# Scatters split, loads reordered and weight sums moved in an attention and two-MoE kernel

### What is the reference?

```python
B, H, S, D = 4, 8, 576, 64                    # attention, window 128, a slope for each head
scores = scale * q @ k.T                      # masked to 0 <= rel < 128, bias -slope * |rel|
attn = softmax(scores);  x = attn @ v         # x: 2304 tokens x 512

logits = x @ w_gate;  expert_idx = argmax(logits)      # first mixture: 8 experts, 512 -> 1024 -> 512
for e in range(8):
    out[mask_e] = gate_w * (relu(x[mask_e] @ w1[e]) @ w2[e])

p = domain_probs / sum(domain_probs)                   # second mixture: 4 experts, all tokens
for e in range(4):
    out += p[:, e:e+1] * (relu(x @ w1[e]) @ w2[e])
```

### What does the change do?

It has four parts.

1. SyncE issues q, k and v_t of pair 1 ahead of v of pair 0. ScalarE casts k of pair 1 before its first `soften` and q right behind it.
2. `scatter` takes a part of the blocks. Of batch elements 0 and 1 three blocks are scattered behind the split of pair 7 (11) and two behind the split of pair 8 (12).
3. ScalarE's loop ends one tile earlier; the six `load_y` come then, and the tile `total - 3` is written out behind them.
4. GpSimd makes the four sums of unit 1 right behind the sums of x of the first group and writes them to the other half of `raw`, which unit 0 has left. ScalarE casts them right behind the blocks. `load_unit(2)` waits for the split of these sums.

```diff
-        SCATTER_AFTER = {2 * PAIRS - 1: 0, 3 * PAIRS - 1: 1}
+        SCATTER_AFTER = {2 * PAIRS - 1: (0, 0, 3), 2 * PAIRS: (0, 3, QT), 3 * PAIRS - 1: (1, 0, 3), 3 * PAIRS: (1, 3, QT)}
...
-            load_v(0, 0)
             load_qk(1, 1)
             load_vt(1, 1)
+            load_v(0, 0)
             load_v(1, 1)
...
                 if u < 2:
                     sp.wait_ge(split_done, E1 * CHUNKS - 1 + u)
+                elif u == 2:
+                    sp.wait_ge(w1_ready, 2)
                 else:
                     sp.wait_ge(w2_ready, u - 1)
...
-            def scatter(b):
+            def scatter(b, first=0, end=QT):
...
-                for r in range(b * QT, (b + 1) * QT):
+                for r in range(b * QT + first, b * QT + end):
...
+            def w1_sums_apart():
+
+                a21, a11, a12, a22 = w1_parts(1)
+                s3, s2, s4, s1 = w1_parts(0)
+                pool.wait_ge(raw_in[1], raw_loads(1))
+                pool.wait_ge(w2_ready, 1)
+                g.tensor_tensor(s1, a21, a22, ALU.add).then_inc(w_sums, 1)
+                g.tensor_tensor(s3, a11, a21, ALU.subtract).then_inc(w_sums, 1)
+                pool.wait_ge(w_sums, SUMS + 1)
+                g.tensor_tensor(s2, s1, a11, ALU.subtract).then_inc(w_sums, 1)
+                pool.wait_ge(w_sums, SUMS + 3)
+                g.tensor_tensor(s4, a12, s2, ALU.subtract).then_inc(w_sums, 1)
...
             pool.wait_ge(x0_sums, 2)
             g.tensor_tensor(t4, b21, t2, ALU.subtract).then_inc(x0_sums, 1)
+            w1_sums_apart()
...
             cast(0, 0, 1, first_q)
+            for a_, h in SPLIT_AT[0]:
+                cast(1, a_, h, second_hi)
...
-            with act.Fori(EARLY, total - 2) as i:
+            with act.Fori(EARLY, total - 3) as i:
                 tile(i, True, True)
...
             for r in range(YG):
                 load_y(r)
+            tile(total - 3, True, True)
             tile(total - 2, True, False, (0, 1))
...
             w1_blocks_high(1)
+            w1_sums_high(1)
             copy_first(0)
             store_y(total - 1)
-            w1_sums_high(1)
```

More of the change, by code:

```diff
@@ L603, in _ @@
                 if n in SCATTER_AFTER:
-                    scatter(SCATTER_AFTER[n])
+                    scatter(*SCATTER_AFTER[n])
             scatter(B - 2)
@@ L682, in w1_sums, with sums_at @@
                     g.tensor_tensor(to, x, y, op).then_inc(w_sums, 1)
+            def w1_sums_apart():
[9 more added lines that the diff above has]
+                g.tensor_tensor(s4, a12, s2, ALU.subtract).then_inc(w_sums, 1)
+            def sums_at(u):
+                return 0 if u == 1 else u % 2
             def w1_sums_low(u):
-                g.tensor_tensor(Ul[u % 2][:, 3:7].rearrange("p o x -> p (o x)"), raw[:, u % 2, 0:4 * KC * P],
+                g.tensor_tensor(Ul[u % 2][:, 3:7].rearrange("p o x -> p (o x)"), raw[:, sums_at(u), 0:4 * KC * P],
                                 Uh[u % 2][:, 3:7].rearrange("p o x -> p (o x)").bitcast(F32),
@@ L757, in _ @@
                     w1_blocks_low(u + 2)
-                    w1_sums(u + 2)
+                    if u >= 0:
+                        w1_sums(u + 2)
                     pool.wait_ge(ws_hi, u + 2)
@@ L825, in _ @@
                     soften(j)
-                if j < 2:
-                    for a_, h in SPLIT_AT[j]:
+                if j == 0:
+                    for a_, h in SPLIT_AT[1]:
                         cast(1, a_, h, second_hi)
@@ L949, in w1_sums_high @@
             def w1_sums_high(u):
-                act.wait_ge(w_sums, SUMS * (u + 1))
-                a.copy(Uh[u % 2][:, 3:7].rearrange("p o x -> p (o x)"), raw[:, u % 2, 0:4 * KC * P]).then_inc(ws_hi, 1)
+                act.wait_ge(w_sums, SUMS * (u + 1) - (u == 1))
+                a.copy(Uh[u % 2][:, 3:7].rearrange("p o x -> p (o x)"),
+                       raw[:, 0 if u == 1 else u % 2, 0:4 * KC * P]).then_inc(ws_hi, 1)
             def copy_first(u):
```

### What did one profiled run look like?

The page is one execution under the profiler, slowest core; times in us unless marked ns, Lnnn a source line. Parts: engine busy times, 40 slices in busy tenths (PEclk is TensorE's granted clock), DMA queues, the critical chain, the costliest instruction groups (busy, mean ns, idle before and its releaser), DMA issues.

```text
span 1251.2 us, 19065 instructions
## 1 busy us (share of the span) xinstructions
PE 1216.4 (97%) x6506; PEld 1070.0 (86%) x6507; DVE 728.0 (58%) x1591; ACT 422.7 (34%) x770; POOL 792.8 (63%) x523
## 2 busy tenths in 40 slices
PE   7999997999999988999999999999999999999997
PEld 6888886888888877999999999999999999999996
DVE  6787686422222215666666666666666666666664
ACT  5655551111111124333333333333333333333330
POOL 4565675656666636556856867568668676666662
PEclk9999999999999988999999999999999999999999
DMA  8567736888878831222222123222211222212111
GB/s 295 179 248 257 278 135 236 305 303 315 298 254 323 307 108 30 74 76 76 76 76 68 68 93 110 77 76 76 76 68 68 77 102 74 68 68 68 68 35 50
DMA packets 46055, 176.41 MB, mean 141 GB/s; under 512 B 9376, under 2 KB 15648, under 8 KB 29600
## 3 DMA queue, kind: packets, MB, share of 16 engines
q1 hardware_dynamic: 28672, 119.70, 27.5%
q0 software_dynamic: 7520, 43.07, 9.2%
q10 hardware_dynamic: 9792, 12.69, 3.1%
HBM read 157.77 MB, written 17.76 MB: 140 GB/s over the span
## 4 chain that ended last, share of the span: by engine, by line
PE 91%; DVE 3%; POOL 2%; DMA 1%; issue 1%; ACT 1%; ACTq 0%; POOLq 0%; DVEq 0%
PE ps L1683 32%; PE ps L1626 28%; PE ps L1550 10%; PE ps L1536 9%; PE ps L1459 5%; PE ps L1442 2%; PE ps L1430 1%; PE ps L1561 1%; PE ps L1431 1%; PE ps L1473 1%; PE ps L1491 1%; POOL k_lo L537 1%; POOL qk_split L545 1%; DVE qk_split L1033 1%; DVE scores_probs L1071 1%
## 5 line engine op out<-in xcount | busy, mean ns | idle before, releaser
L1385 DVE SCALAR_TENSOR_TENSOR out_sums<-ps,share_token,out_sums 128x512 f32<-128x512 f32 x270 | 202.5, 750 | 134.7 <-PE ps L1683 133.6
L1626 PE MATMUL ps<-x_hi,w_hi 128*128 128x384 f32 x672 | 225.5, 335 | 3.5 <-POOL w_lo L685 3.5
L1683 PE MATMUL ps<-w_hi,h_hi 128*128 128x512 f32 x576 | 226.7, 394 | 0.0
L1683 PE MATMUL ps<-w_hi,h_lo 128*128 128x512 f32 x576 | 226.3, 393 | 0.0
L1683 PE MATMUL ps<-w_lo,h_hi 128*128 128x512 f32 x576 | 225.9, 392 | 0.0
L1626 PE MATMUL ps<-x_lo,w_hi 128*128 128x384 f32 x672 | 225.6, 336 | 0.0
L1626 PE MATMUL ps<-x_hi,w_lo 128*128 128x384 f32 x672 | 225.4, 335 | 0.0
L690 POOL TENSOR_TENSOR w_lo<-w_raw,w_hi 128x1024 fp32r<-128x1024 f32 x48 | 115.1, 2398 | 159.0 <-ACT w_hi L940 158.9
L592 POOL TENSOR_TENSOR w_split<-w_raw,w_split 128x2048 fp32r<-128x2048 f32 x31 | 142.2, 4597 | 55.0 <-DMA w_split<-weights 44.6
L966 ACT ACTIVATE h_hi<-ps 128x384 fp32r<-128x384 f32 x192 | 90.3, 492 | 204.3 <-DVE ps L1354 150.1
L682 POOL TENSOR_TENSOR w_raw<-w_raw 128x256 f32<-128x256 f32 x192 | 142.3, 741 | 15.1
(11 more groups left out here) (197 smaller groups left out, 1936.3 us busy)
## 6 DMA issues: line engine op xcount, KB each, us to landing
w_raw<-weights SPq DMA_DIRECT2D x80, 1024.0 KB, 4.9
w_split<-weights POOLq DMA_DIRECT2D x32, 1024.0 KB, 7.7
qk_raw<-q_k_turned SPq DMA_DIRECT2D x16, 1152.0 KB, 6.5
v_one<-v_ones SPq DMA_DIRECT2D x16, 365.0 KB, 3.4
y_sorted<-y ACTq DMA_DIRECT2D x22, 256.0 KB, 2.8
x_rows<-x_by_expert ACTq DMA_DIRECT2D x20, 256.0 KB, 4.0
v_t<-v_turned SPq DMA_DIRECT2D x16, 288.0 KB, 6.9
y_parts<-y_sorted SPq DMA_DIRECT2D x24, 128.0 KB, 4.7
```

Source lines behind the costliest of these rows:

```text
L1385: v.scalar_tensor_tensor(out=a_, in0=ps[:, 4 + t % 3, :], scalar=share_, in1=a_, op0=ALU.mult, op1=ALU.add).then_inc(acc_done, 1)
L1626: last = mm(ps[:, bank, 0:HALF_T], wt[:, w, c * P:(c + 1) * P], xt[:, c, x, :], start=(k == 0), stop=(k == 3 * KC - 1))
L1683: last = mm(ps[:, 4 + t % 3, :], ht[:, f, t * P:(t + 1) * P], wt[:, f, :], start=(k == 0), stop=(k == n - 1))
```

### What were the times without the change?

| | |
|---|---|
| median of 3 runs | 1251.99 us (1247.36 to 1253.62) |
| profiled execution, its own time | 1252.83 us |
| its span | 1251.2 us |
| TensorE matmul busy | 1216.4 us, 97% |
| VectorE busy | 728.0 us, 58% |
| ScalarE busy | 422.7 us, 34% |
| GpSimd busy | 792.8 us, 63% |
| mean granted TensorE clock | 0.986 |
| chain that ended last, TensorE's share | 91% |

### What did the forecast say?

TensorE, busy 97% of the span, gains only where it waits or runs at the lower clock: 1.2 + 0.85 + 5.9 + 6.9 + 2.4 + 0.9 = 18.2 us off 1252.83 gives 1234.6, forecast 1234, range 1228 to 1242.

### Faster or slower?

Faster: a run takes 1.2% less time than it did.

The changed kernel takes 1235.0 us (median of 4 runs, 1234.8 to 1237.4) against 1250.2 for the kernel before on the same chip; the ratio is 0.9878, 95% interval 0.9852 to 0.9904. The forecast was 1234, range 1228 to 1242, faster with a chance of 0.92: the time and the sign came as forecast. The profiled execution took 1235.18 us with a span of 1233.6, 17.6 less than the profiled one before, where 18.2 were forecast. So the sum came near between these two traces (the medians are 15.2 apart), but one of its four terms and most of its clock parts did not come as worked out.

What follows compares the result with a forecast made beforehand.

Steps and rivals of the forecast that it cites:

- Second pair first: At the second pair's q/k split: 1.2 us of waiting won, plus 0.85 us as half the clock's cost.
- Scatters: At pairs 8 and 12: the split waits go, 2.96 us a batch (1.7 wait, 1.3 slow matmuls), 5.9 both.
- y rows: At the gathered y rows: loads land a tile ahead, waits and slow `down` go, 6.9 us.
- Rival (a): At the y rows: the gap stays in part, that term is 2.7 us, time 1238; chance 0.09.
- Sums apart: At the second unit's products: TensorE starts 2.4 us earlier, plus 0.9 us of clock; bounds 1.5 to 4.3.
- Rival (c): Whole kernel: the clock falls as before and only waits go, 10.7 us, time 1241.5; chance 0.06.
- Rival (d): At the third unit's load: its lead gone, it lands late and the kernel is slower, 1259 us; chance 0.02.

Runs made afterwards that it cites:

- run 9: The kernel before, unchanged, profiled once more: span 1247.3 us.
- Run 11: run 4 with the two w_raw loads during attention issued behind the next pair's q, k and v_t in SyncE's order: 1231.4 us, ratio 0.9861.
- run 2: Changed kernel with the four sums moved ahead of GpSimd's wait for the last copy of the first rows, into its idle time: 1232.5 us, ratio 0.9861.
- run 4: Changed kernel with both the sums in GpSimd's idle time and VectorE's last two x_lo subtractions ahead of the last copy_y: 1231.35 us, ratio 0.9849.
- run 1: Changed kernel with only its fourth part taken back, the second unit's sums made in place again: 1237.4 us, ratio 0.989.
- run 10: The changed kernel, unchanged, measured again: 1235.7 us, ratio 0.9888.
- run 3: Changed kernel with only VectorE's order changed, the last two x_lo subtractions ahead of the last copy_y: 1233.1 us, ratio 0.9857.

### Why was the prediction right, and where it was not?

**Second pair first: right.** k's casts run at 9.96 us (forecast 9.95), the pair's scores start 1.04 us earlier (1.2 forecast), and the window of 18 to 20 us has the clock at 1.00 where the earlier trace rows have 0.53. The clock's share was taken as half of 1.7 and came in whole, but behind the same wait the clock also stayed up once in four: for the middle of many runs the price lies between the half and the whole.

**Scatters: right by a price that mixed two things.** GpSimd around the split of pair 8:
```profile
84.24 2.66 POOL L539 TENSOR_TENSOR k_lo<-qk_raw,qk_split 128x1152 fp32r<-128x1152 f32 x1
87.37 2.64 POOL L547 TENSOR_TENSOR qk_split<-qk_raw,qk_split 64x1152 fp32r<-64x1152 f32 x1 [0.47 <-DVE qk_split L1057]
...
92.51 0.91 POOL L583 DMA_INDIRECT x_by_expert<-x,token_place  x1 [0.30 <-issue]
93.44 2.64 POOL L539 TENSOR_TENSOR k_lo<-qk_raw,qk_split 128x1152 fp32r<-128x1152 f32 x1
```
The moved scatters hide behind pair 8's split and pair 9 waits for nothing, as worked out. The price of 2.96 a batch was both too small and too sure. The first batch gained 3.41 (24.30 before, 101.40 - 80.51 = 20.89 now): the 21.34 that the prediction took for two pairs without a wait holds one pair of 10.90 us (107.39 to 118.29), and the stretch of the wait is, without it, two of 10.45. Of the 3.41, 1.86 repeats without any fall of the clock (the same stretch took 106.04 - 83.29 = 22.75 in run 9), and 1.55 is clock, of a kind that came in 5 of 10. The second batch gained 2.7, less because of the 0.5 for v_t at pair 13, which nothing in the prediction foresaw: its load stands behind w_raw and q, k in SyncE's order. Run 11 shows that cause. So 6.1 for 5.9 is in part luck: some 3.2 of it are certain (twice 1.86, less 0.5), the rest fell in the first profile of before.

**y rows: right**, 6.95 for 6.9, and the surest of the clock gains: the fall behind that gap came five times of five. Rival (a) is out, since TensorE's own gap and the slow `down` went with the waits.

**Sums apart: the step that failed.** "In turns, VectorE ends them up to 3 us later, near 485.2, and TensorE's start moves by 0.2." The first half held (469.4 less 468.54 is 0.9 behind the last `down`; forecast 0.4). The step stopped there. It left the last two subtractions and the mixes where they stood before, though copy_y then starts late, both subtractions slip under GpSimd's two splits, now back to back, and take 2.22 and 3.13 us. The mixes came 2.5 us late, so TensorE waited 2.06 inside the first unit's products, and that used up the 2.4. The gap that the prediction left ahead of the second unit's products, released by h_lo, is there (1.36 for 1.1), and in run 2, where the mixes start at 4.1 as before, these products start 8.5 us behind the last `down`, for the 8.4 forecast. Runs 2 and 4 show it: with the sums out of the way 2.4 us come back, with the order on VectorE too 3.4. The rule that the prediction cites from the Trainium skill (SBUF — State Buffer, "Who interferes with whom") agrees with all of these rows; it was applied to five instructions and not to seven. The term of 3.3 in all measured 1.4 between the two first traces and 2.3 against run 1, inside or just under its bounds of 1.5 to 4.3, and what there is of it is clock: one wait of 3.5 became two of 2.06 and 1.36, behind which the clock stayed up, three times of three.

**What balanced the miss.** In the two traces the last `down` gave 1.63 us that nobody forecast. It belongs to no part: a fall that the first profile of before had and twelve others hadn't. The first profile's span is 3.9 us above the second's of the same code, so 17.6 overstates the change; the medians are 15.2 us apart, and in run 10 again 15.2. The forecast's 18.2 lies 3.0 above that. Two of its errors go this way: the 2.4 of waiting in term four, which did not come, and the scatters' 2.6 of clock, priced as certain from one profile. How the difference divides among these and the smaller ones isn't shown. Rival (c)'s 10.7, without any clock, lies 4.5 below. That the time came out within 1 us is luck: the kernel before also ran 1.8 us faster beside the changed one (1250.2) than the 1251.99 shown.

**Loss at the tables, 1.04 us: not settled.** The clock falls in this stretch in all 13 profiles. The first four transposes took 1.0 to 1.1 us in six of the seven profiles with both parts 1 and 2, so it had fallen ahead of them, and 0.67 to 0.76 in the seventh and in the kernels with less; in runs 1 and 10 x_rows came 1.2 and 1.4 us late as well. Which of the two parts brings the fall forward, if not chance, was not tried.

Rival (d) is out: the third unit's load was issued at 474.42 and no product waited for it.

### What carries over to other kernels?

Before moving work of GpSimd into an idle stretch, list all of VectorE's instructions from there to the next thing that TensorE needs, not only those beside it: lateness is passed on, and may push them under GpSimd work that stood clear. When a row shows an instruction start, look for its idle time: with none before it, the engine's own queue set the start and not the releaser one has in mind. A clock fall behind a single wait may be a chance and not a price (behind the three gaps at the y rows it always came); take the wait as certain and the fall by how often it comes in several profiles of the same code.

### What did the runs show of the hardware that was not expected?

- Behind one and the same wait, of 1.6 us with equal work on both sides, TensorE's clock fell to 1.2 GHz in some executions and not in others, at a cost of 1.4 to 2.7 us each (the two pairs around such a wait took 22.8 to 22.9 us without a fall and 24.3 to 25.6 with one). The kernel before, with more such waits, spreads over 7.5 us in ten runs, the changed one over 2.9 in its ten. The Trainium skill (TensorE: Matmul & The Clock Gate, "Part 1: The HAM clock gate") says that the monitor's window runs freely and is not started by the work, which would make the fall such a matter of chance; no run here shows it.
- VectorE instructions that read PSUM kept their time beside GpSimd: copy_y took 0.68 us and the first mix 0.54 in run 3 while GpSimd's split ran from 471.88 to 474.98, where a subtraction out of SBUF took 2.60 in place of 0.95. The Trainium skill (SBUF — State Buffer, "Who interferes with whom") has it that only a VectorE instruction with two inputs in SBUF contends with GpSimd's reads (or one in a 2-port mode); these rows agree.
- The slowing goes both ways and is uneven: GpSimd's split of 1024 columns took 3.10 us beside the subtraction and 2.42 alone; VectorE's took 3.13 and 0.95. Which of the two pays goes by who came first: the sixth subtraction kept 0.95 us where it started 0.17 ahead of the split (run 3), which then took 2.48 for 1.84, and took 2.22 where it started 0.44 behind it (changed kernel), while the split kept its 1.84.
